# Two experts side by side on the column halves of TensorE: 28 slots of two 64-row places in place of 31 slots of 128 rows

**Profile.** The page is one execution under the profiler, slowest core; times in us unless marked ns, Lnnn a source line. Parts: engine busy times, 40 slices in busy tenths (PEclk is TensorE's granted clock), DMA queues, the critical chain, the costliest instruction groups (busy, mean ns, idle before and its releaser), DMA issues. The chain is left out here.

```text
span 1344.8 us, 39421 instructions
## 1 busy us (share of the span) xinstructions
PE 1231.4 (92%) x17878; PEld 960.6 (71%) x17878; DVE 574.5 (43%) x959; ACT 270.3 (20%) x445; POOL 183.4 (14%) x233
## 2 busy tenths in 40 slices
PE   1558999999999999999999999998659999999997
PEld 1558888888888888888888888886445566566654
DVE  4548555465546564645546555321232112121111
ACT  0104121221313131313122121211101111111111
POOL 5001111111111011111111100000011121111110
PEclk9659999999999999999999999897759999999999
DMA  5144323232313122232323221107480001100000
GB/s 78 33 110 118 46 40 56 40 56 40 56 25 62 15 53 40 49 47 42 54 40 56 40 36 30 27 3 267 131 272 20 25 26 32 33 27 30 30 21 7
DMA packets 106955, 74.41 MB, mean 55 GB/s; under 512 B 76735, under 2 KB 97218, under 8 KB 106531
## 3 DMA queue, kind: packets, MB, share of 16 engines
q0 software_dynamic: 11424, 32.62, 13.9%
q1 hardware_dynamic: 72002, 32.79, 9.3%
q10 hardware_dynamic: 23360, 6.44, 2.3%
HBM read 59.22 MB, written 13.73 MB: 54 GB/s over the span
## 5 line engine op out<-in xcount | busy, mean ns | idle before, releaser
L206 PE MATMUL cps<-wout,hT 128*128 128x320 f32 x768 | 232.1, 445 | 0.6 <-issue 0.6
L206 PEld LDWEIGHTS cps<-wout,hT 128*128 128x128 f32 x768 | 138.2, 190 | 53.3 <-issue 0.7
L257 DVE SCALAR_TENSOR_TENSOR hT<-hT 128x512 f32<-128x512 f32 x96 | 65.7, 684 | 181.8 <-ACT hT L233 181.6
L1656 PE MATMUL ey_ps<-w,ehT 128*128 x496 | 138.7, 433 | 0.4 <-DVE ehT L1731 0.4
L190 PE MATMUL cps<-xT_high,win_high 128*128 128x256 f32 x384 | 122.5, 319 | 3.0 <-PEq L1072 2.2
L1637 PE MATMUL eh_ps<-w,exT 128*128 x248 | 118.3, 600 | 2.0 <-DVE exT L1719 2.0
L1656 PEld LDWEIGHTS ey_ps<-w,ehT 128*128 128x128 f32 x496 | 91.9, 190 | 35.5 <-issue 1.1
L233 ACT COPY hT<-cps 128x512 f32<-128x512 f32 x96 | 56.2, 585 | 297.5 <-PE cps L194 287.7
L190 PE MATMUL cps<-xT_high,win_low 128*128 128x256 f32 x384 | 108.7, 283 | 0.0
L190 PE MATMUL cps<-xT_low,win_high 128*128 128x256 f32 x384 | 108.7, 283 | 0.0
L1731 DVE COPY ehT<-ehT_ps 128x512 f32<-128x512 f32 x31 | 21.5, 692 | 188.3 <-PE ehT_ps L1646 188.3
(11 more groups left out here) (217 smaller groups left out, 1949.3 us busy)
## 6 DMA issues: line engine op xcount, KB each, us to landing
w<-in_moe_w SPq DMA_DIRECT2D x8, 1280.0 KB, 14.4
w<-in_moe_w SPq DMA_DIRECT2D x8, 1024.0 KB, 11.7
wa<-in_w POOLq DMA_DIRECT2D x12, 320.0 KB, 7.9
wa<-in_a POOLq DMA_DIRECT2D x12, 320.0 KB, 8.3
bk<-in_b POOLq DMA_DIRECT2D x24, 160.0 KB, 4.6
bk<-in_k POOLq DMA_DIRECT2D x24, 160.0 KB, 5.1
rv<-in_r POOLq DMA_DIRECT2D x24, 160.0 KB, 4.7
rv<-in_v POOLq DMA_DIRECT2D x24, 160.0 KB, 5.1
```

Of the source, the lines that this page charges most:

```text
L206: mm = nc.tensor.matmul(ps[:, OO + s, 0:DM], hT[:, i % 2, h, s * P:s * P + P], wout[:, 2 * i + h, :], start=(i == 0 and h == 0), stop=(i = ...
L257: nc.vector.scalar_tensor_tensor(out=hT[:, i % 2], in0=h, scalar=SLOPE, in1=h, op0=ALU.mult, op1=ALU.max).then_inc(hT_out, 1)
L1656: mm = nc.tensor.matmul(y_ps[:, s % 2, 0:DM], hT[:, half, f, :], wt["w2"][:, bass.ds(e, 1), half * 4 + f, :], start=(half == 0 and f == 0) ...
```

**Old kernel.**

| | before |
|---|---|
| time, median of 3 runs (lowest to highest) | 1347.04 us (1343.73 to 1349.09) |
| the profiled execution: time, span | 1347.04 us, 1344.8 us |
| busy over the span: TensorE, VectorE, ScalarE, GpSimd | 1231.4, 574.5, 270.3, 183.4 us |
| from 1100 to 1200 us: TensorE, VectorE, ScalarE busy | 100.00, 20.36, 15.51 us |
| granted TensorE clock from 1100 to 1200 us | 1.00 |
| from 980 to 1000 us: TensorE busy, DMA share | 10.47 us, 1.04 |

**Reference program.**

```python
def _moe2_ref(x, w_gate, w1, w2):          # x 3072 x 320, w1 8 x 320 x 1024, w2 8 x 1024 x 320, float32
    logits = x @ w_gate
    expert_idx = np.argmax(logits, axis=1)
    ...
    gate_w = probs[np.arange(N), expert_idx]
    for e in range(E):
        mask = expert_idx == e
        xe = x[mask]
        h = np.maximum(xe @ w1[e], 0.0)
        ye = h @ w2[e]
        out[mask] = gate_w[mask, None] * ye
```

**Patch.** A slot now holds two places of 64 rows, and each place has an expert of its own. There are 48 + 7 places, so 28 slots. The first place goes through columns 0 to 63 of the array with weights picked where they lie; the second goes through columns 64 to 127 with weights that ScalarE (w1, rows 0 to 255) and VectorE (w2) copy into fixed tiles for each slot. The last 64 rows of w1 of both places are copied by VectorE, and multiply in four 64 x 64 quadrants. The mask goes. The up product now stands whole ahead of the down product of the slot before. The core of the diff; the routing changes only in sizes (64 rows for 128, 56 places for 31 slots) and loses the mask's steps.

```diff
-SLOTS = NT + E - 1
+
+HT = P // 2
+PLACES = 2 * NT + E - 1
+SLOTS = (PLACES + 1) // 2
...
-    wt = {"w1": sb("w1", [P, E, 2, F2]), "w1c": sb("w1c", [P, E // 2, F2]),
+    wt = {"w1": sb("w1", [P, E, 2, F2]), "w1c": sb("w1c", [P, E, F2 // 2]),
...
-            step(nc.vector.tensor_scalar(base[:], base[:], float(P), None, ALU.mult))
+            step(nc.vector.tensor_scalar(base[:], base[:], float(HT), None, ALU.mult))
...
-        RX, RY = 4, 3
+        RX, RY = 3, 3
         xs = sb("xs", [P, RX, DM])
         xd = sb("xd", [P, 2, 2 * K3])
         xT = sb("exT", [P, 2, 3, P])
         h = sb("eh", [P, 2, 512])
         hT = sb("ehT", [P, 2, 4, P])
         y = sb("ey", [P, RY, DM])
+        wc = sb("ewc", [P, 2, F2 // 2])
+
+        w1b = sb("ew1b", [P, 2, F2])
+        w2b = sb("ew2b", [P, NF, DM])
...
-            def up(s, half, e, pair):
-                if half == 0:
-                    pe.wait_ge(x_ready, s + 1)
+            def up_last(s):
+
+                pe.wait_ge(x_ready, s + 1)
+                pe.wait_ge(wc_ready, s + 1)
                 if s >= 1:
-                    pe.wait_ge(h_ready, 2 * s - 1 + half)
+                    pe.wait_ge(h_ready, 2 * s)
+                for g in range(2):
+                    for half in range(2):
+                        mm = nc.tensor.matmul(h_ps[halves[g], half, :], xT[halves[half], s % 2, 2, HT * g:HT * g + HT],
+                                              wc[halves[half], g, :], start=True, stop=False)
+                mm.then_inc(last_made, 1)
+
+            def up(s, half, e):
+
+                pe.wait_ge(w1b_ready, 2 * s + half + 1)
                 cols = slice(half * 512, half * 512 + 512)
-                for j in range(3):
-                    rhs = (wt["w1"][:, bass.ds(e, 1), j, cols] if j < 2 else wt["w1c"][:, bass.ds(pair, 1), cols])
-                    mm = nc.tensor.matmul(h_ps[:, half, :], xT[:, s % 2, j, :], rhs,
-                                          start=(j == 0), stop=(j == 2))
+                for j in range(2):
+                    nc.tensor.matmul(h_ps[halves[0], half, :], xT[:, s % 2, j, 0:HT],
+                                     wt["w1"][:, bass.ds(e, 1), j, cols], start=False, stop=(j == 1))
+                    mm = nc.tensor.matmul(h_ps[halves[1], half, :], xT[:, s % 2, j, HT:P], w1b[:, j, cols],
+                                          start=False, stop=(j == 1))
                 mm.then_inc(h_made, 1)
 
             def turn_h(s, half):
@@ -1652,54 +1665,65 @@
                     pe.wait_ge(wt["last"], E * 16)
                 if half == 0 and s >= 2:
                     pe.wait_ge(y_ready, s - 1)
+                pe.wait_ge(w2b_ready, s + 1)
                 for f in range(4):
-                    mm = nc.tensor.matmul(y_ps[:, s % 2, 0:DM], hT[:, half, f, :],
-                                          wt["w2"][:, bass.ds(e, 1), half * 4 + f, :],
-                                          start=(half == 0 and f == 0), stop=(half == 1 and f == 3))
+                    first, last = half == 0 and f == 0, half == 1 and f == 3
+                    nc.tensor.matmul(y_ps[halves[0], s % 2, 0:DM], hT[:, half, f, 0:HT],
+                                     wt["w2"][:, bass.ds(e, 1), half * 4 + f, :], start=first, stop=last)
+                    mm = nc.tensor.matmul(y_ps[halves[1], s % 2, 0:DM], hT[:, half, f, HT:P], w2b[:, half * 4 + f, :],
+                                          start=first, stop=last)
                 if half == 1:
                     mm.then_inc(y_made, 1)
 
             turn_x(0)
+            turn_x(1)
             before = None
             for s in range(SLOTS + 1):
                 if s < SLOTS:
-                    e = pe.value_load(rt["expert"][0:1, s:s + 1], min_val=0, max_val=E - 1)
-                    pair = pe.value_load(rt["pair"][0:1, s:s + 1], min_val=0, max_val=E // 2 - 1)
-                    up(s, 0, e, pair)
-                if s >= 1:
-                    turn_h(s - 1, 0)
-                    turn_h(s - 1, 1)
-                if s < SLOTS:
-                    up(s, 1, e, pair)
-                    if s + 1 < SLOTS:
-                        turn_x(s + 1)
+                    e = pe.value_load(rt["expert"][0:1, 2 * s:2 * s + 1], min_val=0, max_val=E - 1)
+                    up_last(s)
+                    up(s, 0, e)
+                    up(s, 1, e)
                 if s >= 1:
                     down(s - 1, 0, before)
                     down(s - 1, 1, before)
-                before = e
+                if s < SLOTS:
+                    turn_h(s, 0)
+                    turn_h(s, 1)
+                    if s + 2 < SLOTS:
+                        turn_x(s + 2)
+                    before = e
 
         @block.scalar
         def _(act):
+            def first_rows(s):
+                e = act.value_load(rt["expert"][0:1, 2 * s + 1:2 * s + 2], min_val=0, max_val=E - 1)
+                for half in range(2):
+                    cols = slice(half * 512, half * 512 + 512)
+                    if s >= 1:
+                        act.wait_ge(h_made, 2 * s - 1 + half)
+                    nc.scalar.copy(w1b[:, :, cols].unsqueeze(1), wt["w1"][:, bass.ds(e, 1), :, cols]).then_inc(w1b_ready, 1)
+
+            act.wait_ge(wt["early"], E * 16)
+            first_rows(0)
             for s in range(SLOTS + 1):
                 if s < SLOTS:
-
                     act.wait_ge(h_made, 2 * s + 1)
                     if s >= 1:
                         act.wait_ge(h_turned, 2 * s - 1)
                     nc.scalar.activation(h[:, 0, :], h_ps[:, 0, :], ACT.Relu).then_inc(h_ready, 1)
+                if s + 1 < SLOTS:
+                    first_rows(s + 1)
                 if s >= 1:
-                    act.wait_ge(h_turned, 2 * s)
-                    if s >= 2:
-                        act.wait_ge(y_made, s - 1)
-                    act.wait_ge(hT_ready, 2 * s - 1)
-                    nc.scalar.copy(hT[:, 1].rearrange("p f t -> p (f t)"), hT_ps[:, 1, :]).then_inc(hT_ready, 1)
-                if s >= 1:
-
                     act.wait_ge(y_made, s)
                     if s - 1 >= RY:
                         act.wait_ge(stored[(s - 1) % RY], 16 * ((s - 1) // RY))
                     nc.scalar.mul(y[:, (s - 1) % RY, :], y_ps[:, (s - 1) % 2, 0:DM],
                                   meta[:, s - 1, 1:2].bitcast(F32)).then_inc(y_ready, 1)
+                if s < SLOTS:
+                    act.wait_ge(h_turned, 2 * s + 2)
+                    act.wait_ge(hT_ready, 2 * s + 1)
+                    nc.scalar.copy(hT[:, 1].rearrange("p f t -> p (f t)"), hT_ps[:, 1, :]).then_inc(hT_ready, 1)
 
         @block.vector
         def _(dve):
@@ -1715,28 +1739,47 @@
                 if s >= 2:
 
                     dve.wait_ge(h_made, 2 * s - 2)
-                nc.vector.tensor_copy(xT[:, s % 2, 0:2, :].rearrange("p j t -> p (j t)"), x_ps[:, 0:2 * P])
-                nc.vector.tensor_scalar(xT[:, s % 2, 2, :], x_ps[:, 2 * P:3 * P], rt["mine"][:, s:s + 1], None,
-                                        ALU.mult).then_inc(x_ready, 1)
+                nc.vector.tensor_copy(xT[:, s % 2].rearrange("p j t -> p (j t)"), x_ps[:, 0:3 * P]).then_inc(x_ready, 1)
+
+            def last_rows(s):
+                for g in range(2):
+                    e = dve.value_load(rt["expert"][0:1, 2 * s + g:2 * s + g + 1], min_val=0, max_val=E - 1)
+                    if s >= 1:
+                        dve.wait_ge(last_made, s)
+                    ins = nc.vector.tensor_copy(wc[:, g:g + 1, :], wt["w1c"][:, bass.ds(e, 1), :])
+                ins.then_inc(wc_ready, 1)
+
+            def second(s):
+                e = dve.value_load(rt["expert"][0:1, 2 * s + 1:2 * s + 2], min_val=0, max_val=E - 1)
+                if s >= 1:
+                    dve.wait_ge(y_made, s)
+                nc.vector.tensor_copy(w2b[:].unsqueeze(1), wt["w2"][:, bass.ds(e, 1), :, :]).then_inc(w2b_ready, 1)
 
             x_in(0)
             x_out(0)
-            for s in range(SLOTS + 1):
+            dve.wait_ge(wt["late"], 2 * 16)
+            last_rows(0)
+            x_in(1)
+            x_out(1)
+            for s in range(SLOTS):
                 if s + 1 < SLOTS:
-                    x_in(s + 1)
+                    last_rows(s + 1)
+                if s + 2 < SLOTS:
+                    x_in(s + 2)
+                dve.wait_ge(h_made, 2 * s + 2)
                 if s >= 1:
-                    dve.wait_ge(h_turned, 2 * s - 1)
-                    if s >= 2:
-                        dve.wait_ge(y_made, s - 1)
-                    nc.vector.tensor_copy(hT[:, 0].rearrange("p f t -> p (f t)"), hT_ps[:, 0, :]).then_inc(hT_ready, 1)
-                if s < SLOTS:
-                    dve.wait_ge(h_made, 2 * s + 2)
-                    if s >= 1:
-                        dve.wait_ge(h_turned, 2 * s)
-                    dve.wait_ge(h_ready, 2 * s + 1)
```

(54 more changed lines are left out.)

**Predicted.** TensorE was taken to set the time where the change acts. From 1347 us, 44 less for the expert stage and 5 more for exposed copies gave 1308 us, range 1290 to 1345.

**After the run.** The edit saved 2.8% of the run time.

| | before | after |
|---|---|---|
| time, median | 1345.74 us (4 runs, 1343.73 to 1349.09) | 1308.14 us (4 runs, 1306.64 to 1308.70) |
| ratio after to before, 95% interval | | 0.9716 (0.9693 to 0.974) |
| span of the profiled execution | 1344.8 us | 1307.0 us |

The change makes the kernel 37.6 us faster. The time before is here that of all its runs beside the changed kernel, so it is a little under the 1347.04 of the first table.

The account below looks back on a forecast made before the run.

Parts of the forecast that it names:

- The sum of the expert stage: Expert stage on TensorE: 31 slots, 331 us, become 28 slots of 10.25 us, 287 us, so 44 us less.
- The 0.45 us for shape changes and imperfect overlap: Per slot on TensorE: added to 9.8 us for three changes of array shape and imperfect overlap of the quadrants, giving 10.25.
- That long streams overlap as the short ones do: Up and down products: the two column halves really stream together, as 40-column attention instructions did at 29 ns, not 34.
- The rival that the halves take turns on long streams: Up and down products double, a slot about 18 us, the kernel 1525 us; no chance of its own, slower overall 0.15.
- Weight loads that no longer hide: Rival: loads exposed behind narrow matmuls add 1.4 us per slot, kernel 1347 us; no chance of its own given.
- The step that missed: Start of the expert stage: only w2's first copy, ahead of the first down product, is exposed; with w1's first copies, 5 us.
- The copy of w2: VectorE, each slot: 2560 elements take about 3.1 us at most; with its other copies under 7 of 10.25 us.

**Why the prediction was right, and where a step missed.**

**Main cause.** TensorE was the engine without gaps before (100.00 of 100 us), and it is so after. The two column halves of the array stream at the same time, so a slot of two experts costs no more than a slot of one cost (10.26 us against 10.66), and there are 28 instead of 31. The number that shows it: when the same products stand in an order that puts the second place behind the first, from the same weights, the slot goes from 10.26 to 13.65 us and the kernel from 1308.14 to 1401.05 us (one run), slower than before the change.

**The sum of the expert stage** was said to be 31 slots of 10.67 against 28 of 10.25 us, 44 us less. The period is 10.26 us, and 31 x 10.66 - 28 x 10.26 is 43.2 us. From routing's end on, the trace is 38.8 us shorter, so the two ends of the stage gave back 4.4 us, where 5 were reckoned. The 43.2 divides into three terms, each with its own measurement:

- three slots fewer: 3 x 10.66 = 32.0 us gained. With three slots added to the changed kernel it took 1335.91 us, and its trace was 31.3 us longer from the first transposes of h on.
- the quadrants, their own change of shape taken off: 28 x 0.70 = 19.6 us gained. With that step in two column halves instead the kernel took 1325.28 us, 17.1 more, at 10.96 us a slot.
- narrow shapes and the changes between them: 28 x 0.30 = 8.4 us lost. A slot with all the passes of before, on halves, takes 10.96 us against 10.66.

**The 0.45 us for shape changes and imperfect overlap** was an allowance, not read from a row, and it fits: before, 12,672 columns took 10.67 us, 0.842 ns each; the 11,648 of a slot after would take 9.81 us, and it takes 10.26. In the timeline after, most of it lies at the changes of shape: about 0.1 us ahead of the transposes and of the quadrants, and 0.17 above two passes' 0.85 in the quadrants' 1.02 us, of which about 0.1 again stands between the last quadrants' passes (from 1157.87 us, 0.43 us long) and the up product (1158.38). The Trainium skill, TensorEngine Tiling (Array Packing), Key Properties, says that a change of the tiling mode drains TensorE; the trace agrees, with about 0.1 us ahead of each new shape.

**That long streams overlap as the short ones do** was the doubtful step, read from 64 instructions of 40 columns that started 29 ns apart on the halves. It holds in full: pairs of 320 and of 512 columns start 0.01 us apart, and the next pair comes after the time of one. The rival that the halves take turns on long streams, with 1525 us, did not happen.

**Weight loads that no longer hide** behind a narrow matmul, the rival with 1347 us, did not happen either: passes follow at 0.27 and 0.43 us, the same as on the full array. Its 1.4 us a slot was read from no row.

**The step that missed: where the copies cost.** It was said that the first copy of w2, after the late weight load, would be exposed ahead of the first down product, and with the first copies of w1 add 5 us. The size was nearly right, as the medians with and without copies differ by 4.9 us. The place was wrong in its main part.

TensorE never waits for the first copy of w2. The load of w2 was over at about 1000 us (DMA share 0.99 from 998 to 1000 us, 0.10 from 1000 to 1002), the copy ran from 1014.56 to 1016.06 us beside the second slot's up product, and the first down product started at 1018.22. TensorE waits 2.1 us for the last copy, since no up product of a next slot covers it; without copies it waits 0.43 us there. Soon after that idle stretch the granted clock was 0.50 for 3.2 us, another 1.6 us, which came with the copies and went with them, though not by the wait alone: with the first place ahead of the second the wait was 2.11 us and the clock stayed at 1.00.

At the start the copies cost about 2.4 us from routing's end to the first transposes of h: 18.4 us with them, 16.0 without. This part was named, as the first copies of w1: VectorE's copy of its last rows makes TensorE wait 2.18 us ahead of the second slot's transposes, against 0.78 without copies. The rest, 1.2 us, came in the first up product, where the granted clock from 1007 to 1009 us was 0.50 with the copies and 1.00 without. So the added waits are 1.7 + 1.4 = 3.1 us, and the low clock added 1.6 + 1.2 = 2.8, which was in no term. That the term's total came out right is partly luck.

**The copy of w2** was put at 3.1 us at most, from a two-source operation; it takes 1.60 us, and VectorE is busy for 4.3 us of a slot where under 7 were reckoned. In the middle of the stage that changes nothing, since TensorE does not wait for the copies there. At the end it does, and a copy of 3.1 us would have lengthened the last wait by about 1.5 us, an estimate from the two durations.

**How far the sum can be trusted.** The stage ahead of the experts, which the change does not touch, ended between 963.7 and 968.8 us in the profiled executions of the changed kernel and its variants. So it is luck that 1308 and 1308.14 lie 0.1 us apart; the period of the slot is the firm part.

**What to carry to other kernels.**

Where a list of work has to be padded to whole slots, two half slots side by side on the column halves of the array take the padding down at almost no cost per slot, if the products of the two halves alternate in the program; one half's whole group after the other's gives back more than that (1401.05 us here, against 1346.96 before). What feeds the second half may be copied by idle engines as long as another slot's products cover the copy, so look at the first and the last slot, where nothing does. Look there at the granted clock too, which can add to a short wait of TensorE.

**What the runs showed of the hardware that was not expected.**

- Products of different column halves start out of program order. With all of the first place ahead, the second place's first pass started at 1152.18 us, ahead of three of the first place's passes (1152.61, 1153.04, 1153.46). The Trainium skill, TensorE: Matmul & The Clock Gate, The mechanism (in Part 3, Packing small matmuls), says that matmuls start and end strictly in program order; this run differs, and the measurement decides.
- A float32 product's two passes do not hold up its neighbour: the first pass of the second half starts 0.01 us after the first pass of the first half, though the second pass of that one is still to come.
- Four 64 x 64 quadrants, eight passes of 512 columns, take 1.02 us, where two passes alone take 0.85.
- GpSimd's issue of a gather takes 1.85 us where it falls beside VectorE's copy of w2, and 0.975 us in the kernel without copies. Groups of lines from 1100 to 1200 us, of the changed kernel and then of the one without copies:

```profile
L1600 POOL DMA_INDIRECT xs<-x_rows,meta x10 | 18.5, 1854 | 3.0 <-issue 3.0
L1756 DVE COPY ew2b<-w 128x2560 f32 x10 | 16.0, 1603 | 1.9 <-issue 1.9
```

```profile
L1600 POOL DMA_INDIRECT xs<-x_rows,meta x10 | 9.8, 975 | 3.0 <-issue 3.0
```

  The kernel without copies lacks ScalarE's too, but one kernel shows the same: in the changed kernel GpSimd's issue of a scatter takes 1.02 us in most slots, and 1.65 and 1.64 us in two near the end, where it starts beside the copy of w2 (at 1280.60 us with the copy at 1280.57, and at 1290.51 with the copy at 1290.50).

  The Trainium skill, GPSIMD Engine Reference, Specifications, says that GpSimd shares SBUF interfaces with VectorE, with contention where VectorE runs in a two-port mode or reads two SBUF inputs; the runs fit that, though no run shows in which mode this copy ran. It costs no time here.
- The fall of the clock to 1.2 GHz for some 3 us came in the last down product of all three profiled kernels that have the 2.12 us wait ahead of it and alternate the places (the changed kernel, the one with three more slots, the one without quadrants), 0.6 to 1.5 us after TensorE had begun again. It did not come without copies, where the wait was 0.43 us, nor with the first place ahead of the second, where the wait was 2.11 us too and the granted clock 1.00 from 1384 to 1388 us and 0.99 from 1388 to 1393. So the wait alone does not always bring it; that wait and two halves streaming at once go with it here. Each is a single profiled execution, and what the cause is stays open.
